# The identity added in place to A's high half, in a chunked delta-rule attention with two MLPs

## The edit

A separate tile `ad`, which held the 64x64 diagonal blocks of A's high half with the identity added, is dropped, and the identity is added in place in `ah`. The doubling and the start of Z read `ah`, the start of Z in two instructions of 64 partitions. The low half `al` needs `ah` as it was, so it is computed ahead of the addition. The check (I + A) w0 leaves out its product with the identity, as `ah` now holds it.

```diff
--- before.py
+++ after.py
@@ -123,7 +123,6 @@
             al = [ab(f"al{i}", [128, H, C], F16) for i in range(3)]
             ph = ab("ph", [128, H, C], F16)
             pl = ab("pl", [128, H, C], F16)
-            ad = [ab(f"ad{i}", [128, H, HC], F16) for i in range(2)]
             X = [ab(f"X{i}", [128, H, HC], F16) for i in range(2)]
             Z = [ab(f"Z{i}", [128, H, HC], F16) for i in range(2)]
             IP = [ab(f"IP{i}", [128, H, HC], F16) for i in range(2)]
@@ -537,7 +536,7 @@
 
                 for h in range(H):
                     for r in HALVES:
-                        ins = pe.matmul(pP[r, h * HC:(h + 1) * HC], ad[u.p][r, h, :],
+                        ins = pe.matmul(pP[r, h * HC:(h + 1) * HC], ah[u.p3][r, h, r],
                                         X[u.p][r, h, :] if lev else ident_h[r, :], start=True, stop=True)
                 ins.then_inc(s_p_done[u.p], 1)
 
@@ -646,11 +645,10 @@
             def apply_ia(d):
 
                 pe.wait_ge(s_w0, d.n + 1)
-                pe.wait_ge(s_al, 2 * d.n + 2)
-                pe.matmul(pA[:, 0:HD], ident16[:, :], w0[:, :], start=True, stop=False)
+                pe.wait_ge(s_ad, d.n + 1)
                 for h in range(H):
-                    pe.matmul(of_head(pA, h), ah[d.p3][:, h, :], of_head(w0, h), start=False, stop=False)
-                    ins = pe.matmul(of_head(pA, h), al[d.p3][:, h, :], of_head(w0, h), start=False, stop=h == H - 1)
+                    pe.matmul(of_head(pA, h), ah[d.p3][:, h, :], of_head(w0, h), start=True, stop=False)
+                    ins = pe.matmul(of_head(pA, h), al[d.p3][:, h, :], of_head(w0, h), start=False, stop=True)
                 ins.then_inc(s_aw_done, 1)
 
             def refine(d):
@@ -1414,11 +1412,10 @@
                 mask(u, odd, p32, 1, s_pm)
 
             def diagonal_blocks(x):
-                dve.wait_ge(s_ah, x.n + 1)
-                if x.k:
-                    dve.wait_ge(s_p_done[x.p], 7 * (x.k - 1) + LEV)
+
+                dve.wait_ge(s_al, 2 * x.n + 2)
                 for r in HALVES:
-                    ins = nc.vector.tensor_tensor(ad[x.p][r, :, :], ah[x.p3][r, :, r],
+                    ins = nc.vector.tensor_tensor(ah[x.p3][r, :, r], ah[x.p3][r, :, r],
                                                   ident_h[r, :].unsqueeze(1).to_broadcast([HC, H, HC]), ALU.add)
                 ins.then_inc(s_ad, 1)
 
@@ -1436,8 +1433,10 @@
                 dve.wait_ge(s_ad, x.n + 1)
                 if x.k:
                     dve.wait_ge(s_z_done[x.p], 6 * (x.k - 1) + LEV - 1)
-                nc.vector.tensor_tensor(Z[x.p][:, :, :], ad[x.p][:, :, :], zmask[:].unsqueeze(1).to_broadcast([128, H, HC]),
-                                        ALU.mult).then_inc(s_z0, 1)
+                for r in HALVES:
+                    ins = nc.vector.tensor_tensor(Z[x.p][r, :, :], ah[x.p3][r, :, r],
+                                                  zmask[r].unsqueeze(1).to_broadcast([HC, H, HC]), ALU.mult)
+                ins.then_inc(s_z0, 1)
 
             def masked(u, lev):
                 if u.n == 0 and lev == FIRST_LEVELS:
@@ -1546,6 +1545,8 @@
             mask_a(first, 0)
             mask_a(first, 1)
             dve.wait_ge(s_consts, 3)
+            low_a(first, GROUPS[0])
+            low_a(first, GROUPS[1])
             diagonal_blocks(first)
             start_z(first)
             masked(first, 0)
@@ -1570,8 +1571,6 @@
                     if d and s == 1:
                         low_p(d, GROUPS[1])
                         residual(d)
-                    if e and s == 2:
-                        low_a(e, GROUPS[1])
                     if d and s == 2:
                         low_u(d)
                     if l and s == 3:
@@ -1600,13 +1599,13 @@
                     if l and s == 6:
                         mask_p(l, 0)
                     mlp(part, s, slice(1, None))
-                    if e and s == 2:
-                        low_a(e, GROUPS[0])
                     if x and s == 3:
                         mask_a(x, 1)
                     if l and s == 6:
                         mask_p(l, 1)
                     if x and s == 4:
+                        low_a(x, GROUPS[0])
+                        low_a(x, GROUPS[1])
                         diagonal_blocks(x)
                     if even and s == 5:
                         inverse_norm(n // UB + 1)
```

## What the kernel has to compute

```python
# _attn_ref: per batch and head a state of D x D, step by step over the sequence
k_n = k / (np.linalg.norm(k, axis=-1, keepdims=True) + 1e-06)
for t in range(S):
    kt, vt, bt = (k_n[:, :, t], v[:, :, t], beta[:, :, t, None])
    y[:, :, t] = np.einsum('bhd,bhde->bhe', q[:, :, t], state)
    v_old = np.einsum('bhde,bhd->bhe', state, kt)
    state = state + bt[:, :, :, None] * np.einsum('bhd,bhe->bhde', kt, vt - v_old)
...
# _moe_ref: h = x @ w_in; return (h * sigmoid(h)) @ w_out
...
# _moe2_ref: gate P = exp(logits - max), 8 rounds of row and column scaling, then
for e in range(E):
    h = np.maximum(x @ w1[e], 0.0)
    out += P[:, e:e + 1] * (h @ w2[e])
```

## Where the time went without the edit

| | |
|---|---|
| Time, median of 3 runs | 2173.82 us (2173.82 to 2175.06) |
| The profiled execution | 2173.39 us, its span 2171.7 us |
| TensorE (PE) busy | 2109.6 us, 97% of the span |
| VectorE (DVE) busy | 1584.2 us, 73% |
| ScalarE (ACT) busy | 1005.1 us, 46% |
| GpSimd (POOL) busy | 703.6 us, 32% |
| PE's share of the chain that ended last | 83% |
| DVE's share of it | 6% |

### One profiled run, no edit

One profiled execution on the slowest core, in us unless ns is written; L12 is line 12 of the kernel. 1 busy time (PEld: TensorE's weight loads), 2 busy tenths in 40 slices (PEclk: granted clock), 3 DMA queues, 4 the chain that ended last, 5 costly groups with the idle time before them and its releaser, 6 DMA issues.

```text
span 2171.7 us, 58693 instructions
## 1 busy us (share of the span) xinstructions
PE 2109.6 (97%) x25270; PEld 1599.0 (74%) x25270; DVE 1584.2 (73%) x3321; ACT 1005.1 (46%) x1896; POOL 703.6 (32%) x639
## 2 busy tenths in 40 slices
PE   4799999999999999999999999999999999999999
PEld 3678888888888776667777667777666777766776
DVE  7887787887874477777777777777777777777666
ACT  4666666666664444333334433334443333443333
POOL 5134433444422423343322321332332232232112
PEclk9899999999999999999999999999999999999999
DMA  4211111111000200000000000000000000000000
GB/s 132 55 24 21 24 25 21 25 24 25 18 17 2 88 2 30 1 30 30 1 30 30 1 30 30 1 2 30 30 1 30 30 1 30 30 1 1 30 30 30
DMA packets 92834, 54.21 MB, mean 25 GB/s; under 512 B 75776, under 2 KB 89088, under 8 KB 92192
## 3 DMA queue, kind: packets, MB, share of 16 engines
q1 hardware_dynamic: 88672, 43.95, 7.2%
q10 hardware_dynamic: 3904, 6.50, 0.9%
HBM read 45.72 MB, written 4.72 MB: 23 GB/s over the span
## 4 chain that ended last, share of the span: by engine, by line
PE 83%; DVE 6%; POOL 4%; ACT 4%; issue 3%; DVEq 0%; POOLq 0%
PE pC L821 17%; PE pM L811 16%; PE pA L821 9%; PE pM L734 8%; PE pZ L811 8%; PE pP L811 8%; PE pM L718 4%; PE pX L821 4%; PE pP L540 2%; POOL norm L946 1%; PE pX L563 1%; PE pZ L567 1%; PE pC L512 1%; POOL mid L967 1%; DVE a L1398 1%
## 5 line engine op out<-in xcount | busy, mean ns | idle before, releaser
L1041 POOL TENSOR_TENSOR mid<-s,mid 128x1024 f16<-128x1024 f32 x144 | 306.5, 2129 | 971.7 <-ACT mid L1292 971.7
L821 PE MATMUL pC<-wop,mid 128*128 128x192 f16 x4608 | 396.5, 246 | 0.0
L811 PE MATMUL pM<-x,wop 128*128 128x512 f16 x1728 | 388.6, 379 | 0.0
L821 PEld LDWEIGHTS pC<-wop,mid 128*128 128x128 f16 x4608 | 381.8, 98 | 0.0
L811 PEld LDWEIGHTS pM<-x,wop 128*128 128x128 f16 x1728 | 169.1, 98 | 203.5
L1281 ACT ACTIVATE h<-pP 128x512 f32<-128x512 f32 x96 | 57.3, 597 | 500.2 <-PE pP L811 500.2
L1292 ACT ACTIVATE mid<-s 128x1024 f16<-128x1024 f32 x192 | 203.0, 1057 | 141.8 <-DVE s L1699 140.2
L967 POOL TENSOR_TENSOR mid<-g,mid 128x256 f16<-128x256 f32 x192 | 154.9, 811 | 248.1 <-ACT mid L1173 247.2
L718 PE MATMUL pM<-x,mid 128*128 128x256 f16 x1728 | 207.6, 274 | 9.4 <-DVE g L1505 8.8
L821 PE MATMUL pA<-wop,mid 128*128 128x192 f16 x2304 | 205.8, 246 | 1.9 <-DVE mid L1677 1.9
L734 PE MATMUL pM<-mid 128*128 128x256 f16 x1728 | 201.4, 273 | 1.1 <-DVE g L1505 0.4
(11 more groups left out here) (235 smaller groups left out, 3584.7 us busy)
## 6 DMA issues: line engine op xcount, KB each, us to landing
stage<-in_moe_w SPq DMA_DIRECT2D x15, 1536.0 KB, 6.5
x<-in_q SPq DMA_DIRECT2D x24, 192.0 KB, 2.6
v_in<-in_v SPq DMA_DIRECT2D x24, 192.0 KB, 2.6
out<-mid SPq DMA_DIRECT2D x12, 384.0 KB, 2.4
k_in<-in_k SPq DMA_DIRECT2D x23, 192.0 KB, 3.5
x<-in_moe_w_in ACTq DMA_DIRECT2D x1, 3072.0 KB, 10.8
x<-in_moe_w_out ACTq DMA_DIRECT2D x1, 3072.0 KB, 12.9
wop<-in_moe_w SPq DMA_DIRECT2D x1, 1536.0 KB, 10.3
```

The lines of the kernel that those rows point to most:

```text
L811: ins = pe.matmul(dst[:, :], a, b, start=kd == 0 and m_ == 0, stop=kd == KD - 1 and m_ == 2)
L821: ins = pe.matmul(bank_[:, i * DH:(i + 1) * DH], a, b, start=start and i == 0 and j == js[0] and m_ == 0, stop=stop and i == 1 and j == js ...
L1041: nc.gpsimd.tensor_tensor(aop[:, 1, S1:, j, :], s32[:, g % 2, :, :], aop[:, 0, S1:, j, :], ALU.subtract).then_inc(s_s_lo, 1)
```

## On the chip

The edit cost 0.8% of the run time.

The changed kernel took 2191.55 us (median of 4 runs, 2189.95 to 2193.68) against 2173.82 us for the kernel before. The ratio is 1.008 with a 95% interval of 1.0068 to 1.0092, so it is 17.7 us slower. The profiled execution took 2193.68 us, and its span is 2192.0 us, 20.3 us over the span of before.

A forecast was written before the change was run, and what follows sets the result against it. TensorE was taken to set the time nearly everywhere, with VectorE counting in the lead-in. Saving -3.4, lead-in +2 and waits in first-MLP periods +2 sum to +0.6 us, so 2174.4 us, range 2169.5 to 2181.

The forecast's parts named there:

- The move in the steady periods: Ten periods with the first MLP product: 0.2 us more TensorE waiting for q's low half each, 2 us in all.
- the strongest rival: Same ten periods: the moved 1.4 us isn't absorbed, 14 us, about 2186 us; chance of slower by over 0.2%: 0.27.
- Its size on VectorE: Ahead of the diagonal addition: both halves of A's low part take 2 x 0.70 = 1.4 us on VectorE.
- The saving: Identity product removed: 0.17 us of TensorE in about 20 of 24 units, 3.4 us gained.
- The lead-in: First units: Z's second start, up to 2.4 us, and the first unit's low half, up to 1.4; taken as 2 us.

## Review

### Why the prediction was wrong

The prediction said 2174.4 us, no measurable change, range 2169.5 to 2181. It came to 2191.55 us. The main cause is the new place of A's low half. The low half must be taken before the identity is added, so 1.4 to 1.8 us of VectorE work moved ahead of q's low half. The attention runs in periods, one per unit (a chunk of one batch); every second one from period 4 on, ten in all, also carries the first MLP product with its sigmoid, and in these TensorE reads q's low half with no slack. TensorE's wait for it rose from 6.6 to 29.4 us. With that move made alone the kernel took 2190.84 us, and with everything of the change but the move 2172.26 us.

- **The move in the steady periods: the step that failed.** I took 0.2 us more waiting in each of the ten periods with the first MLP product, 2 us in all, and named the whole length, 1.4 us each or 14 us, as the strongest rival. The rival was right in kind, and even its size was too small. From 120 to 720 us the waits for q's low half went from 1.2 to 19.0 us. In the period around 296 us of the kernel before, q's low half ended at 297.54 us and TensorE ended its work in front of the reader at 297.53. There was nothing to absorb anything. I had two facts. The first was a row of 7.2 us of idle time at this reader. Of that, 6.6 us were for q's low half, in four waits up to 127 us, and only the last of them, 1.2 us, fell in one of the ten periods; in the nine others TensorE didn't wait for it at all. The second was that VectorE was only 79% busy between 300 and 500 us, and I let it decide. Neither says how much slack a period has; only the timeline of one does. Moved only in these ten periods, the low half cost 18.4 us. Put behind q's low half, it made TensorE wait 29.0 us for the next product instead, and the kernel took 2211.86 us.
- **Its size on VectorE.** I took 1.4 us for the two halves. In the periods with the first MLP product they took 1.80 us in their new place, and TensorE's wait was 1.82 us.
- **What the freed place gives back.** I named no return from it. With the move alone, units 7 and 8 show it: their copies of q's high half start 5.26 and 7.01 us late against the kernel before, and unit 6's is 5.80 us late, so 0.54 us is won back in a pair of periods and 1.75 us lost. TensorE's wait for the sigmoid products fell from 8.8 to 4.0 us. It is the reason why the loss isn't larger.
- **The clock.** I didn't foresee that a new gap would cost more than its length. Four of the ten gaps after 120 us were followed by a fall to 1.2 GHz, at 1.3 us each.
- **The saving.** I said 3.4 us, as TensorE is full. The product's removal alone gave 2.2 us by the medians (ratio 0.9992, 0.9982 to 1.0001). Half of the gain per unit in the steady periods turned into waiting for VectorE's sigmoid product, which rose from 8.8 to 10.4 us.
- **The lead-in.** I said 2 us for the second start of Z and the first unit's low half together. In the changed kernel the copy of unit 3's q, which stands just ahead of the first of the ten waits, started at 130.72 instead of 124.53 us, 6.2 us late. With the move alone it was 3.3 us late; both figures hold up to about 1.1 us of chance. TensorE's first wait for the diagonal blocks rose from 5.0 to 7.5 us (6.5 with the move alone). What the term left out is that q's low half is late in the lead-in too: TensorE's first three waits for it rose from 5.4 to 10.4 us in the changed kernel. The second start of Z alone gave 2174.02 us, no difference.

These terms make up the loss, as an estimate from single executions. In the changed kernel a pair of steady periods without a dip takes 57.61 us (from 305.49 to 363.10) where it took 56.67 (from 295.53 to 352.20), so ten pairs lose 9.4 us; four dips cost 5.2 us; the lead-in costs 6.2 us. That is 20.8 us, against 20.3 us of span.

The lead-in of the changed kernel is 2.7 to 2.9 us longer than that of the move alone. 1.1 us of it is older than anything the change touches: an early instruction of GpSimd, on the tile `causal` at 3.70 us, took 1.39 us instead of 0.56 and the next 0.95 instead of 0.72, so the masks for which the first unit waits came at 17.27 instead of 16.17 us. A further 1.4 us come between units 2 and 3, where TensorE waited 3.59 us for q's low half and not 2.12. Why is open.

### What to carry to other kernels

When an in-place update saves a tile and an instruction, ask which reader needs the old value. That reader must now run before the update, at the place of the update, and what stands behind it in that engine's queue comes later. Before such a move, take one period of the timeline for each kind of period. For each of the next results in the queue, subtract the end of the result from the time at which its reader's engine was done with the work in front of the reader: that difference is the slack. Here it was nothing in one kind of period, while 1.9 us lay between result and reader in the other, where the same move made no wait. The average busy share of the engine doesn't show it. The gap from result to reader alone can mislead by a little: 0.06 us stood there both with a wait and without one. A saving on a full engine is worth only as much as the engines that feed it are ahead, and here that was half.

### What the runs showed of the hardware

- The same two VectorE instructions of the low half took 1.29 us in a period with the second MLP product (275.63 us) and 1.80 us in one with the first (305.51 us), where GpSimd's product `mid<-g,mid` ran beside them. The GpSimd product took 1.75 us for two at 305.01 us where two took 1.48 us at 295.06 in the kernel before. That the two engines slow each other there is a reading of these rows and wasn't tested by a run.
- An instruction of 64 partitions took as long as one of 128: the start of Z was 0.416 us on average as one instruction, and each of its two halves has a median of 0.42 us (a mean of 0.54, as some took up to 1.07).
- In the changed kernel TensorE, busy for 8.59 of the 9 us from 240 to 249 us, waited 1.84 us for a VectorE result and then ran at 1.2 GHz until about 254.5 us. Of its ten waits for this result after 120 us four were followed by such a fall, and what decides which isn't shown.
